# Two chunks' gate operations in turn on VectorE, and ln and exp ahead of the gate's high part on ScalarE

**Trace summary.** The page is one execution under the profiler, slowest core; times in us unless marked ns, Lnnn a source line. Parts: engine busy times, 40 slices in busy tenths (PEclk is TensorE's granted clock), DMA queues, the critical chain, the costliest instruction groups (busy, mean ns, idle before and its releaser), DMA issues.

```text
span 791.2 us, 16107 instructions
## 1 busy us (share of the span) xinstructions
PE 772.5 (98%) x5403; PEld 721.5 (91%) x5403; DVE 688.1 (87%) x1252; ACT 562.3 (71%) x1139; POOL 303.9 (38%) x406
## 2 busy tenths in 40 slices
PE   8999999898999999999999999999999999999998
PEld 7788787897889999999999999999999999999988
DVE  7999999899998898889888988898889888988853
ACT  4555646788887787778777877787778777877643
POOL 5999998122232323232323232323232323232311
PEclk9999999999999999999999999999999999999999
DMA  9999998200000000000001000100000000000000
GB/s 217 228 248 254 245 265 220 62 1 4 27 1 11 31 11 10 11 31 10 10 10 30 10 10 10 30 10 10 10 30 10 10 10 0 11 11 12 1 20 31
DMA packets 93558, 42.96 MB, mean 54 GB/s; under 512 B 80648, under 2 KB 90448, under 8 KB 93520
## 3 DMA queue, kind: packets, MB, share of 16 engines
q1 hardware_dynamic: 88128, 28.77, 15.2%
q0 software_dynamic: 4592, 13.58, 5.8%
q10 hardware_dynamic: 800, 0.15, 0.1%
HBM read 33.04 MB, written 9.44 MB: 54 GB/s over the span
## 4 chain that ended last, share of the span: by engine, by line
PE 66%; DVE 21%; ACT 6%; issue 4%; DMA 2%; DVEq 0%; POOL 0%; SPq 0%; ACTq 0%; POOLq 0%
PE h_ps L1196 17%; PE acc_ps L1223 16%; PE y_ps L1179 12%; PE z_ps L1241 11%; DVE chunks_bp L553 3%; DVE work L1517 2%; DVE rec L1509 2%; DVE den L1505 2%; DVE chunks_att L666 2%; PE z_ps L1251 2%; PE chunks_y L427 2%; DVE den L1415 1%; ACT rec L1272 1%; ACT g_hi L1346 1%; PE chunks_ring L345 1%
## 5 line engine op out<-in xcount | busy, mean ns | idle before, releaser
L1402 POOL TENSOR_TENSOR g_lo<-work,g_hi 128x384 fp32r<-128x384 f32 x128 | 130.7, 1021 | 397.6 <-ACT g_hi L1346 397.6
L1196 PE MATMUL h_ps<-x,w 128*128 (+1 forms) x1134 | 223.1, 341 | 3.6 <-DVE work L1420 2.4
L1223 PE MATMUL acc_ps<-g_hi,w 128*128 128x384 f32 x768 | 218.3, 338 | 0.0
L1196 PEld LDWEIGHTS h_ps<-x,w 128*128 128x128 f32 x1134 | 198.9, 188 | 9.9 <-DVE work L1420 6.6
L1223 PEld LDWEIGHTS acc_ps<-g_hi,w 128*128 128x128 f32 x768 | 141.2, 188 | 0.2 <-POOL g_lo L1402 0.2
L1223 PE MATMUL acc_ps<-g_lo,w 128*128 128x384 f32 x384 | 129.6, 338 | 0.0
L1325 ACT ACTIVATE h<-h_ps 128x384 f32<-128x384 f32 x126 | 60.7, 482 | 95.3 <-PE h_ps L1196 95.3
L1415 DVE SCALAR_TENSOR_TENSOR den<-h,ncoef,den 128x384 f32<-128x384 f32 x128 | 78.8, 615 | 39.0 <-ACT den L1327 37.6
L1241 PE MATMUL z_ps<-w,x 128*128 128x512 f32 x396 | 99.9, 397 | 2.8 <-DVE lnT L1527 2.8
L1179 PE MATMUL y_ps<-w,lnT 128*128 128x384 f32 x528 | 99.9, 338 | 0.0
L1346 ACT ACTIVATE g_hi<-work 128x384 fp32r<-128x384 f32 x128 | 68.1, 532 | 41.1 <-DVE work L1517 38.0
(11 more groups left out here) (168 smaller groups left out, 1091.8 us busy)
## 6 DMA issues: line engine op xcount, KB each, us to landing
chunks_kin<-in_k_dram SPq DMA_DIRECT2D x32, 144.0 KB, 4.1
chunks_vin<-in_v_dram SPq DMA_DIRECT2D x16, 288.0 KB, 4.7
wstage<-in_moe_w_in_dram POOLq DMA_DIRECT2D x9, 512.0 KB, 5.2
attention_out<-solu SPq DMA_DIRECT2D x64, 72.0 KB, 2.8
out_dram<-ysb SPq DMA_DIRECT2D x24, 192.0 KB, 1.8
work<-in_alpha_dram SPq DMA_DIRECT2D x30, 144.0 KB, 4.2
chunks_qin<-in_q_dram POOLq DMA_DIRECT2D x28, 144.0 KB, 4.9
x<-attention_out SPq DMA_DIRECT2D x7, 576.0 KB, 3.9
```

The costliest lines, as they stand in the source:

```text
L1196: mm = nc.tensor.matmul(h_ps[:, s % 2, 0:TT], w1[:, wz, kc, s * P:(s + 1) * P], xs[:, xz, kc, :], start=(n == 0), stop=(n == 3 * KC - 1))
L1223: mm = nc.tensor.matmul(acc_ps[:, dc, 0:TT], w2[:, wz, f, dc * P:(dc + 1) * P], rhs, start=(f == 0 and n == 0), stop=(f == FC1 - 1 and n = ...
L1402: nc.gpsimd.tensor_tensor(g_lo[:, 1 - o, :], gate[:, 1 - o, :], g_hi[:, 1 - o, :].bitcast(F32), ALU.subtract).then_inc(glo_done, 1)
```

**Timings so far.**

| what | us |
|---|---|
| time, median of 3 (lowest to highest) | 795.2 (792.4 to 796.5) |
| the profiled execution: time, span | 793.2, 791.2 |
| busy: PE, DVE, ACT, POOL | 772.5, 688.1, 562.3, 303.9 |
| PE busy in 340 to 420 us (one whole tile) | 79.60 of 80 |
| PE busy in 180 to 200 and 210 to 240 us (first tile) | 17.87 of 20, 28.46 of 30 |
| start to start of the first `z` product of two tiles | 79.2 |
| nine matmuls of `h`, or of the gate by `w_out` | 1.59 each |
| start to start of two L1415 in the first tile (203.24, 206.79) | 3.55 |
| start to start of neighbours on DVE in a step, one dependent on the other or not | 0.58 to 0.66, 0.53 |

**Computes.**

```python
h = x @ w_in                                  # 3072 x 2048
P = a[0] + a[1] * h + a[2] * h**2 + a[3] * h**3
Q = 1.0 + np.abs(b[0]) * np.abs(h) + np.abs(b[1]) * h**2
x2 = (P / (Q + 1e-06)) @ w_out                # 3072 x 384
# second layer: z = x2 @ w_in2, softmax times z, layer norm, @ w_out2
```

**Change tried.** VectorE's helper is split in three, and its parts stand between the operations of the chunk before. ScalarE's ln and exp of chunk g now come before the copy of the gate's high part of chunk g-1.

```diff
@@ ScalarE, step s
                         if s == 2 and ended(i) and not i_is(i, 1):
                             x2_hi(i)
+                        if g is not None and not (i_is(i, 0) and s == 0):
+                            reciprocal(g, o)
                         gc = chunk(i, s, 1)
                         if gc is not None:
                             act.wait_ge(g_done, gc + 1)
...
-                        if g is not None and not (i_is(i, 0) and s == 0):
-                            reciprocal(g, o)
@@ VectorE, step s
                             nc.vector.scalar_tensor_tensor(out=den[:, p, :], in0=den[:, p, :], scalar=1.0 + EPS_Q, in1=rec[:, p, :],
                                                            op0=ALU.add, op1=ALU.mult).then_inc(err_done, 1)
+                        if g is not None:
+                            denominator(g, o)
                         if gp is not None:
                             dve.wait_ge(err_done, gp + 1)
                             nc.vector.scalar_tensor_tensor(out=rec[:, p, :], in0=den[:, p, :], scalar=2.0, in1=rec[:, p, :],
                                                            op0=ALU.subtract, op1=ALU.mult).then_inc(rec_done, 1)
+                        if g is not None:
+                            numerator_times_h(g, o)
                         if gp is not None:
...
                             nc.vector.scalar_tensor_tensor(out=gate[:, p, :], in0=num[:, p, :], scalar=ncoef[:, 0:1], in1=rec[:, p, :],
                                                            op0=ALU.add, op1=ALU.mult).then_inc(g_done, 1)
-                        if g is not None and not (i_is(i, 0) and s == 0):
-                            denominator_and_numerator(g, o)
+                        if g is not None:
+                            numerator(g, o)
```

More of the change, by code:

```diff
@@ L1411, in _, with denominator @@
             def _(dve):
-                def denominator_and_numerator(g, o):
+                def denominator(g, o):
                     dve.wait_ge(hw_ready, g + 1)
@@ L1416, in denominator_and_numerator, with numerator_times_h, numerator @@
                                                    op0=ALU.mult, op1=ALU.add).then_inc(den_ready, 1)
+                def numerator_times_h(g, o):
                     dve.wait_ge(num0_done, g + 1)
                     nc.vector.tensor_tensor(num[:, o, :], num[:, o, :], h_ps[:, o, 0:TT], ALU.mult).then_inc(num1_done, 1)
+                def numerator(g, o):
                     dve.wait_ge(num1_done, g + 1)
@@ L1455, in _ @@
                 dve.wait_ge(coef_ready, 1)
-                denominator_and_numerator(0, 0)
+                denominator(0, 0)
+                numerator_times_h(0, 0)
+                numerator(0, 0)
                 scan.vector(dve)
@@ L1498, in body @@
                         g = chunk(i, s, 0)
+                        if i_is(i, 0) and s == 0:
+                            g = None
                         gp = chunk(i, s, 1)
```

**Effect.** Run time went up by 3.0%.

The changed kernel takes 817.5 us (816.4 to 820.9), the kernel before 792.9 us (792.4 to 796.5) in the runs beside it. The ratio is 1.0295, with a 95% interval of 1.0274 to 1.0315: slower by 24.6 us, against a forecast of 810.

A forecast was written before the change was run, and what follows sets the result against it. The prediction took TensorE to set the time. Seven later tiles at 2 us (14) plus 2 us for the first tile gave 795 + 16 = 811 us; it predicted 810 us, range 797 to 822.

The forecast's parts named there:

- TensorE sets the time, so little can be given back: TensorE, busy 79.60 of 80 us in a whole tile, leaves little to gain there, and some 3 us in the first tile.
- An independent operation between dependent ones makes VectorE's six shorter: On VectorE, interleaving separates dependent operations, so its six operations take about 3.2 us instead of 3.4.
- The loop takes 3.7 us a step: VectorE's denominator to gate, then ScalarE's copy, square and absolute value, together 3.7 us; ScalarE's split, squares and shift come on top.
- the second half of the forecast: ScalarE's split (1.0 us), squares (1.3) and shift (0.5) come on top of the 3.7 us loop.
- 2 us a tile in the later tiles: Three short TensorE steps in a row make splits late; 2 us a tile, below the walk, as TensorE's delay lets others catch up.
- 2 us in the first tile: In the first tile the loop's 3.7 us replaces a step of 3.55 us, adding about 2 us.

**Why the prediction was right, and where its sizes were off.**

The forecast was 810 us, between 797 and 822, slower; 817.5 was measured, a loss of 24.6 us. The main cause is the one forecast: a loop over two engines. VectorE waits for the absolute value of chunk g before it makes `rec` and the gate of chunk g-1, and ScalarE, in its own order, can't start chunk g+1 before it has copied that gate. With GpSimd's low part shortened to 16 columns and the loop in place the kernel took 812.0 us (2.0% above the kernel before); with the same short low part and the gate's copy moved so that ScalarE waits for nothing held back, it took 793.4 us, as long as before the change. The second cause, not forecast, is a clash of VectorE with GpSimd at SBUF: the short low part alone took 4.7 us off the 22.2 that the full change adds between the first weight load of `h` and the last, and the loop holds the other 17.5.

- "TensorE sets the time, so little can be given back": right. It was busy for 79.60 of 80 us before. With loop and clash both gone the first tile was 4.1 us shorter (some 3 were named as what could be had there), and the total the same as before the change.
- "An independent operation between dependent ones makes VectorE's six shorter": right and nearly worthless. VectorE's idle time before the gate fell from 14.0 to 0.1 us, and its wait for ScalarE grew from 39.0 to 99.3 us.
- "The loop takes 3.7 us a step": without a clash, in the full change with the short low part, steps of the first tile took 3.52 us; with the whole low part they often took 3.75. So the loop was put 0.2 us too long, and it is luck that the clash filled the gap. A bare loop of 3.52 us is no longer than the 3.55 us that a step took before. It costs where ScalarE's other work falls into it, which was the second half of the forecast: in a late tile a step with ScalarE's split took 4.57 us, the next, with its squares, 4.66.
- "2 us a tile in the later tiles": this term was mis-sized. A late tile grew from 79.2 to 82.3 us, 3.1 us. The places were as forecast: TensorE waits 0.90 us for the split of `x2` (2 us late against a margin of under 1 was named, so over 1), 0.61 at the turn and 0.83 for the split of the first block (1 to 2 together), 0.41 in the middle block (some 0.3). The places named add up to over 2.3 us; the sum was then put at 2 because waits would help each other, and they did not: the four waits add up to 2.75 us.
- "2 us in the first tile", by the loop: the size came near (3.4 us), but by luck, as the reason was wrong. With the loop in place and the low part short the first tile was 61.0 us, 0.4 shorter than before; its loss comes with the clash.
- The term that was missing, put at nothing without a reason: GpSimd's low part reads SBUF, and it moved beside VectorE operations with two SBUF inputs, which then take up to 1.37 us for 0.55. Shortening the low part brought the full change from 2.95 to 2.02% above before, about 7 us, of which the traces show 4.7 between the first and the last `h`. On ScalarE's half of the change alone the clash was worth most of 30 us: 825.6 us, and 800.1 with the short low part. I had expected that half to cost nothing.
- Also not in the forecast: 4.6 us ahead of the loop of tiles in the profiled run, where TensorE stood partly idle and its granted clock fell to 0.53. The code there is unchanged. With the full change and the short low part that stretch took 148.6 us at a clock of 1.00, against 152.2 here and 147.5 before, so as far as these traces show it differs between executions and is no cost of the change; why the clock fell in some of them stays open.

The loop without the clash cost 16.0 us (812.0 against 796.0), which is what the forecast had added up, but its parts were wrong both ways: nothing in the first tile where 2 were named, and 3.1 in a later tile where 2 were. That the sum met so closely is luck; the direction and the places are not.

The halves of the change are not a sum. VectorE's order alone took 863.1 us, ScalarE's alone 825.6, both 817.5. With VectorE's new order and ln and exp still behind the copy, those two lie in the loop as well, and a step of the first tile takes 4.5 us; ahead of the copy they are out of it. So ScalarE's half saves 44 us between the first and the last `h` (665.0 to 620.7) once VectorE's is in.

**What to carry to other kernels.**

Before interleaving two chunks on one engine (setting operations of one between those of the other), write down what each moved operation now waits behind, and follow that wait through the in-order queues of the other engines until it comes back: if it does, add up the loop with all the side work that can fall into it, and compare it with the shortest stretch of the engine that sets the time, not with the mean. Reordering also moves what runs at the same time: look at which VectorE operations with two SBUF inputs come to lie beside a GpSimd operation that reads SBUF. When a part of a change is tested alone, it can be worse than the whole, so test the cut of the suspected loop as well.

**What was unexpected in the hardware.**

Here are all overlaps in the trace after of GpSimd's low part (1.02 us by itself) with VectorE operations of 128x384 that read two SBUF inputs (0.55 to 0.61 us by themselves). 88 of these started while GpSimd ran and more than 0.15 us before it ended. 86 of them ended 0.41 or 0.42 us after GpSimd, whatever had been left, so they took 0.60 to 1.37 us. 25 more started in its last 0.15 us and kept their 0.55 or 0.56. VectorE operations of the same size that read one input from PSUM ran beside the low part in their usual 0.55 to 0.61 us.

GpSimd was held in its turn: 30 of its 128 low parts took 1.23 to 1.70 us, and beside each of these a VectorE operation with two SBUF inputs was already running when it started. In two such cases (the low part at 201.20 is one) the next VectorE operation, `err` at 201.48, ran its normal 0.55 us too, though GpSimd's was on record as started before it; the low part took 1.70 us. In the run with ScalarE's order alone 12 of 138 `err` and `rec` operations and input splits did the same, started 0.02 us after a low part that then took 1.44 us.

The Trainium skill, page "SBUF — State Buffer", section "Who interferes with whom", calls the shared port pair an exclusive lock and says that issue order decides who blocks. The trace agrees for 86 of the 88 VectorE operations and for all 30 stretched GpSimd ones; the two cases above differ. A blocked `err` of 0.55 us would end 0.55 us after GpSimd if it could start only then. It ended 0.41 after, so some 0.14 us lie before GpSimd's recorded end, and the ends of GpSimd are only rough in the profile.
